# Output blocks issued in pairs between the block products of a fused attention and feed-forward kernel

**Profile.** One profiled execution on the slowest core, in us unless ns is written; L12 is line 12 of the kernel. 1 busy time (PEld: TensorE's weight loads), 2 busy tenths in 40 slices (PEclk: granted clock), 3 DMA queues, 4 the chain that ended last, 5 costly groups with the idle time before them and its releaser, 6 DMA issues.

```text
span 1239.8 us, 19028 instructions
## 1 busy us (share of the span) xinstructions
PE 1155.5 (93%) x6608; PEld 1008.3 (81%) x6608; DVE 740.9 (60%) x1391; ACT 555.1 (45%) x1023; POOL 569.3 (46%) x581
## 2 busy tenths in 40 slices
PE   4899999997779989899989999899999999999997
PEld 3666666665479988799988999789989999989996
DVE  5778778876766566445664346644676544653442
ACT  4777787776545323332233222454433422342222
POOL 4787778776688765201121012687873101221100
PEclk9999999998999999899999999899999999999999
DMA  6344444442186646474445654287556755556431
GB/s 169 83 116 116 105 115 120 115 113 71 31 309 242 227 169 249 172 262 160 172 153 220 221 188 153 94 324 253 204 205 236 281 195 183 173 186 230 171 136 51
DMA packets 77478, 216.14 MB, mean 174 GB/s; under 512 B 26080, under 2 KB 40416, under 8 KB 68192
## 3 DMA queue, kind: packets, MB, share of 16 engines
q1 hardware_dynamic: 77248, 214.92, 51.6%
q10 hardware_dynamic: 160, 0.30, 0.1%
HBM read 148.15 MB, written 58.20 MB: 166 GB/s over the span
## 4 chain that ended last, share of the span: by engine, by line
PE 78%; DVE 8%; ACT 4%; issue 4%; POOL 3%; DMA 2%; SPq 1%; DVEq 0%; POOLq 0%; ACTq 0%
PE psum L712 13%; PE psum L713 12%; PE psum L714 12%; PE psum L608 7%; PE psum L629 5%; PE psum L579 4%; PE psum L761 4%; PE psum L762 4%; PE psum L759 4%; PE psum L745 4%; PE psum L747 4%; PE psum L746 4%; ACT probs_t L878 3%; DVE h_lo L1274 2%; DVE h_raw L1237 2%
## 5 line engine op out<-in xcount | busy, mean ns | idle before, releaser
L712 PE MATMUL psum<-xs,w_ring 128*128 128x384 f32 x1008 | 344.5, 342 | 17.4 <-DVE two_sum L1237 5.7
L713 PE MATMUL psum<-xs,w_ring 128*128 128x384 f32 x1008 | 343.2, 340 | 0.0
L714 PE MATMUL psum<-xs,w_ring 128*128 128x384 f32 x1008 | 342.1, 339 | 0.0
L1468 POOL TENSOR_TENSOR wo_lo<-wo_raw,wo_hi 128x512 fp32r<-128x512 f32 x72 | 94.8, 1317 | 498.0 <-ACT wo_hi L992 497.9
L712 PEld LDWEIGHTS psum<-xs,w_ring 128*128 128x128 f32 x1008 | 190.4, 189 | 36.6 <-DVE two_sum L1237 8.6
L713 PEld LDWEIGHTS psum<-xs,w_ring 128*128 128x128 f32 x1008 | 190.6, 189 | 8.3
L714 PEld LDWEIGHTS psum<-xs,w_ring 128*128 128x128 f32 x1008 | 190.8, 189 | 0.0
L984 ACT ACTIVATE h_hi<-h_raw 128x384 fp32r<-128x384 f32 x144 | 75.5, 524 | 215.3 <-DVE h_raw L1268 133.0
L1131 DVE TENSOR_REDUCE neg_max<-psum 128x1 f32<-128x576 f32 x144 | 108.5, 754 | 61.5 <-PE psum L579 61.5
L579 PE MATMUL psum<-k_stack,q_stack 128*128 128x288 f32 (+2 forms) x672 | 128.7, 323 | 16.6 <-DVE q_stack L1118 10.0
L608 PE MATMUL psum<-ident,probs 128*128 128x128 f32 x656 | 110.2, 290 | 22.4 <-ACT probs_t L878 20.8
(11 more groups left out here) (86 smaller groups left out, 1952.0 us busy)
## 6 DMA issues: line engine op xcount, KB each, us to landing
w_ring<-w_parts SPq DMA_DIRECT2D x48, 1792.0 KB, 7.3
w_parts<-w_ring SPq DMA_DIRECT2D x24, 1792.0 KB, 6.8
wo_raw<-wo SPq DMA_DIRECT2D x36, 512.0 KB, 3.6
k_raw<-kT SPq DMA_DIRECT2D x30, 288.0 KB, 4.5
q_stack<-q_split SPq DMA_DIRECT2D x60, 144.0 KB, 2.5
w_raw<-wg SPq DMA_DIRECT2D x12, 512.0 KB, 7.9
w_raw<-wv SPq DMA_DIRECT2D x12, 512.0 KB, 8.0
y<-stage SPq DMA_DIRECT2D x3, 1536.0 KB, 6.2
```

The costliest lines, as they stand in the source:

```text
L712: pe.matmul(dst, w_hi, x_hi, start=(fresh and k == 0), stop=False, skip_group_check=True)
L713: pe.matmul(dst, w_hi, x_lo, start=False, stop=False, skip_group_check=True)
L714: mm = pe.matmul(dst, w_lo, x_hi, start=False, stop=(k == 1), skip_group_check=True)
```

**Starting point.**

- median of 3 runs: 1242.45 us (1241.76 to 1242.70)
- profiled execution: 1241.6 us, span 1239.8 us
- PE busy in the span: 1155.5 us (93%)
- DVE, ACT, POOL busy: 740.9, 555.1, 569.3 us
- PE busy, 1000 to 1100 us (layer two): 100.00 of 100 us
- PE busy, 600 to 700 us (layer one): 94.84 of 100 us

**Reference program.**

```python
x = attention(q, k, v, tau)          # 4 batches x 8 heads, 576 tokens, head size 64
x = x.reshape(2304, 512)
# layer one
xn = x / rms * rms_g
g = xn @ w_gate                      # 512 x 1536
x = (silu(g) * (xn @ w_val)) @ w_out # 1536 x 512
# layer two, with its own weights, without the norm
g = x @ w_gate2
out = (silu(g) * (x @ w_val2)) @ w_out2
```

**Modification.** The table of places is replaced. The first dictionary is for output blocks of layer one, the second for those of layer two; "first" is a chunk's unit 0, "last" its unit 5, "norm" unit 3 of the first two chunks, "middle" the others. The order of the blocks among themselves and of the products stays.

```diff
-PLACES = ({"first": (-1, -1, -1, -1, 2, 3, 5, 6), "middle": (2, 3, 5, 6, 8, 9, 11, 12),
-           "norm": (2, 4, 5, 8, 10, 14, 14, 14), "last": (3, 5, 8, 9, 10, 11, 13, 13)},
-          {"first": (-1, -1, -1, -1, -1, -1, 2, 3, 4, 5, 6, 7), "middle": tuple(range(2, 14)),
-           "last": (3, 5, 7, 8, 9, 10, 11, 12, 12, 13, 13, 13)})
+PLACES = ({"first": (-1, -1, -1, -1, 3, 3, 6, 6), "middle": (3, 3, 6, 6, 9, 9, 12, 12),
+           "norm": (3, 3, 6, 6, 10, 10, 14, 14), "last": (4, 4, 7, 7, 10, 10, 13, 13)},
+          {"first": (-1, -1, -1, -1, -1, -1, 3, 3, 5, 5, 7, 7), "middle": (2, 2, 4, 4, 6, 6, 8, 8, 10, 10, 12, 12),
+           "last": (3, 3, 5, 5, 7, 7, 9, 9, 11, 11, 13, 13)})
```

**Effect.** The kernel needs nearly the same time, 0.42% more.

| | before | changed |
|---|---|---|
| median of 20 runs each | 1241.30 us | 1246.55 us |
| lowest and highest | 1236.15, 1243.51 | 1241.18, 1247.51 |
| ratio, 95% interval | 1 | 1.0042 (1.0030 to 1.0054) |
| profiled execution, its span | 1241.6, 1239.8 us | 1246.27, 1244.4 us |
| granted clock, mean of the span | 0.983 | 0.983 |

The changed kernel is slower by 0.42%, some 5.2 us (3.7 to 6.7). Three views of the changed kernel answer to the rows shown of before.

The account below looks back on a forecast made before the run. TensorE was taken as the limit in the two feed-forward layers, each product waiting for its PSUM bank, one of two, to be read. 1242.45 − 2.9 (switches) + 4 (bank waits) = 1243.5 us, range 1239.5 to 1248.5.

Parts of the forecast that it names:

- gain by fewer switches: Both feed-forward layers, TensorE: about 87 product/output-block switches vanish in layer two, 59 in layer one, saving some 2.9 us.
- loss by bank waits: Mainly layer one: of some 60 newly tight distances before a PSUM bank's reuse, one in six waits, about 4 us.
- One price for each switch: TensorE in ordinary units: product behind an output block 1.06 us, behind a product 1.04, so each switch seems to cost 0.02.
- layer one's runs of three: Runs of two products become three; places 1, 4, 7, 10 lose all output work before their bank is wanted, 1.04 us later.
- layer two nearly free of them: Layer two's middle units: two output blocks still lie between almost every product and its bank's reuser; hardly a wait added.
- VectorE's 0.75 us for an eviction: A prompt eviction ends 0.75 us after the product's last issue, leaving 0.3 before its bank is wanted in layer one.
- the count behind the forecast: Bank waits in the kernel before: 11 costing 4.5 us, 0.41 each, the basis for pricing newly tight distances.
- The strongest way to a gain that was named: VectorE keeps up with layer one's runs of three, nearly the whole switch gain stays: 1239.8 us; faster by over 0.2%: 0.22.
- the slow side for bank waits: Every weight-splitting unit stalls at each tight place, about 1249 us; slower by over 0.2%: 0.37.

**Why the time went up, by more than forecast and by another path.**

The forecast was 1243.5 us against 1242.45, about 1 us more, in a range of 1239.5 to 1248.5; the medians rose by 5.2 us, to 1246.55. A product below is one of a unit's fourteen block products of six matmuls; seven belong to the unit's value half. An output block is the work that the table of places spreads among them. A unit is a sixth of a chunk.

**The main cause.** The change rewrites seven rows of places, and two of them cost the time: those of the last unit of each chunk. With only those two rows changed the kernel took 1248.33 us beside 1241.71 (ratio 1.0065, 1.0044 to 1.0086); with the whole change but those rows it took 1241.03 (ratio 0.9999, 0.9980 to 1.0017). In the last unit the third product of the value half gets one output block more ahead of it in layer one (four instead of three) and two more in layer two (six instead of four); the fifth product likewise (six instead of five, and eight instead of six). VectorE has a chain to run from there to the end of the chunk: hidden values, their low parts, the input parts of the next chunk. TensorE's next unit opens with output blocks that want these low parts: in layer one the first of them waits for the third of four, in layer two the fourth block for the second. Each of the three waits for it in layer one rose from 4.7 to 5.7 us, and two new waits of 1.2 us came in layer two, +5.3 us in all.

**How the chain is delayed.** Two runs separated the gates in layer one. One block more ahead of the third product alone: waits of 5.5 us, because GpSimd's input low parts start later and VectorE's run beside them, 2.34 instead of 1.51 us. One block more ahead of the fifth product alone: 5.3 us, because VectorE's start later, though they then run free in 1.02 us. Both: 5.7 us; in the twelfth unit VectorE's chain then ends 0.84 us later than before, and TensorE, with fewer switches, reaches the boundary 0.2 us earlier. To bring the fifth product forward without the third gave 0.1 us a boundary: VectorE's pair started 0.9 us earlier but took 2.19 us beside GpSimd's. In layer two no run separated the gates. The Trainium skill, page "SBUF — State Buffer", section "Who interferes with whom", states that a VectorE instruction with two SBUF inputs contends with a GpSimd instruction that reads SBUF; the trace agrees with its 1.02 us alone and 2.34 us beside a GpSimd pair of 2.30.

**The step that failed: the boundary was left out.** The prediction had two terms, a gain by fewer switches and a loss by bank waits, and said nothing of the waits on the hidden low parts, the largest in the list of waits: 14.1 us in three. In the last unit of layer one's chunks VectorE's chain, not TensorE's work, sets when the next chunk goes on. The missing term of 5.3 us is as large as the whole measured effect of 5.2.

**The gain by fewer switches: right kind, half its size.** It was put at 0.02 us a switch, 0.12 us for an ordinary unit of layer two and 2.9 us in all. The unit went from 23.20 to 22.92 us, 0.28; fifteen ordinary units of both layers gave 3.9 us. From the start of the sixth unit to that of the last TensorE's work without its waits became 6.2 us shorter. One price for each switch was the wrong model: with output blocks in threes, which leaves fewer switches than pairs, the unit took 23.00 us, and in fours 22.93.

**The loss by bank waits: near in size by luck, in other places.** The forecast was about 4 us, in layer one's runs of three, with layer two nearly free of them. From 430 us on, the waits for the products' banks rose by 2.3 us, 1.9 of them in layer two: 1.1 in the first units of two chunks, which became 0.6 us longer each for a wait on the eviction of the second product, which lost the single output block behind the third, and the rest in units beside weight splitting. In layer one's ordinary units from the eighth on the runs of three cost nothing: they became 0.24 to 0.27 us shorter, so VectorE's 0.75 us for an eviction does fit in 1.04. One early ordinary unit did pay, 0.7 us more waits and 0.27 us more length. The other 1.9 us of waits came around the norm, in the fourth, fifth and eleventh unit: the places of the fourth and tenth unit, where the norm of the next chunk is made, have a row of their own, which was changed too. That row cost more than these waits: the fourth unit became 1.3 us longer, and the tenth and eleventh are 0.25 and 0.7 us longer than in a kernel that has the pairs in ordinary units but the old row here. The prediction gave it no term of its own. And the count behind the forecast, 11 waits of 4.5 us in the kernel before, took the two layers to begin near 440 us; their first product starts at 340.3, and six more bank waits of 6.8 us lie ahead of 440.

**The sum.** The forecast was −2.9 + 4, about +1 us. From the start of the sixth unit to that of the last the profiles give −6.2 for the work, +5.4 for the waits at the boundaries and +3.0 for all other waits, +2.2 us; the third and fourth unit add about 1.6. These 3.8 us lie within the interval of the measured rise, 3.7 to 6.7; the remaining 1.4 us up to the medians' 5.2 are not assigned, and the first units and the clock behind the long waits scatter by more than that. So it was luck that the range held the time: it had been drawn wide to the slow side for bank waits, while the extra came from the boundaries and the gain was twice the forecast. The strongest way to a gain that was named, VectorE keeping up with the runs of three, did come true in nearly all ordinary units, and the kernel was still slower.

**Where the gain lies.** With all eight output blocks of layer one's last unit behind the sixth product of the value half or later, and nothing else changed, the boundary waits fell from 14.1 to 3.6 us and the kernel took 1227.78 us beside 1243.21, ratio 0.9878. The blocks that open the next units took 12.8 instead of 18.8 us there, since the granted clock no longer fell to 1.2 GHz. With the pairs in ordinary units beside that it took 1222.53 us, ratio 0.9836. The output blocks are the filler; where VectorE's chain sets the end they belong behind what feeds it.

**What to carry to other kernels.**

Before moving filler work on a saturated engine, look at the largest wait of that engine, even if the change seems to act elsewhere: it says which chain sets the pace at the seams, and whatever is placed ahead of that chain's first producers may be paid there: one block of 1.05 us more ahead of the first alone cost 0.8 us a boundary, ahead of both gates 1.0. To take one away from ahead of a single gate gave 0.1, because another engine's work was then in the way. Filler belongs behind the producers at a seam, and may be grouped in steady stretches, where it is worth what the rows say, here about 1% of a unit.

A small saving that repeats and a small loss that repeats can hide each other in the median: the changed kernel without its last rows gave a ratio of 0.9999 with 4.1 us more waits. The lengths of single units, compared kernel by kernel, kept them apart where runs that scatter over 7 us did not. Before a sum of waits is set against a change of the span, both must cover the same stretch: here the units that scatter most lay ahead of the window in which the waits were counted.

**What the runs showed of the hardware that was not expected.**

- A wait of TensorE costs more than its length once it is long. After waits of 3.3 to 5.7 us, the four opening blocks of the next unit took 5.6 to 7.1 us, against 4.27 after a wait of 1.2 us. Beside the long waits the granted clock fell from 2.4 to 1.2 GHz and rose again some way into the next work: in the kernel before it fell inside the wait at the first and third boundary (798.16 us is the end of the third wait, 795.8 the fall), and 0.5 us behind the wait's end at the second. Around the wait of 1.2 us it stayed at 2.4 GHz. The Trainium skill, page "TensorE: Matmul & The Clock Gate", part 1, "What's actually happening", has the throttled state as the default that activity releases; these rows agree.
- VectorE's two-input subtractions took 1.02 us for two when GpSimd was idle and 2.34 us beside GpSimd's own two, which themselves went from 2.08 to 2.30 us. Work that starts earlier can therefore end hardly earlier, as the run with the fifth product brought forward showed: 0.9 us earlier at the start, 0.2 at the end.
- A product behind two output blocks took 1.044 us, behind one, three or four 1.06 us. No run here says why.
